# Gate folded into the attention steps, first batch routed while the second runs, two fixed tiles of the first token's expert, last dense block by output tile

## The diff under test

The router's work on x moves into the attention steps: each step also turns one 128 by 128 piece of x, in the same PSUM bank as the probabilities, copies both at once, and multiplies the piece of the step before with the gate's weights. The partial logits of the four pieces of a tile are summed on VectorE. The first batch is ranked and placed in steps 30 to 38, its rows are scattered while the second batch runs, and the first expert's weights are loaded and split in steps 40 to 51. The first token's expert always gets its first two tiles from the first batch; if it has fewer than 256 tokens there, the room is padded with zero rows. The loop over units is unrolled. The last dense block computes all of its hidden chunks first and then finishes one output tile after the other; it keeps the hidden values where the gate's weights were.

```diff
+HEAD = 2
+MAXT = TJ + E - 1 + HEAD
...
+        def h2_at(b, c, a):
+
+            return w_mlp(c, 0, a) if isinstance(b, int) and b == LAST else h2T[:, c % 2, a, :]
...
-            load_chunks(e0, 0, range(HALF - 1))
-            sp.wait_ge(x_sent[0], 16 * GT)
-            load_chunks(e0, 0, (HALF - 1,))
-
-            sp.wait_ge(xin_in, 16)
+            load_chunks(e0, 0, range(HALF))
+            load_v(NSTEP // TQ - 1, 1)
             load_chunks(e0, 0, range(HALF, WCH))
             sp.wait_ge(info_ready, 1)
             n_used = sp.value_load(info[0:1, I_NU:I_NU + 1], min_val=1, max_val=E)
-            sp.wait_ge(xin_in, 32)
+            begin = sp.value_load(info[0:1, I_BEGIN:I_BEGIN + 1], min_val=JB + 1, max_val=MAXT)
             with sp.Fori(1, E) as u:
...
+            def scatter(g):
+                pool.wait_ge(slots_ready, g + 1)
+                if g == 0:
+                    pool.wait_ge(pads_zeroed, 16 * HEAD * E)
+                for j in range(g * GT, (g + 1) * GT):
+                    pool.indirect_dma_start(xs, bass.IndirectOffsetOnAxis(ap=xslot[:, j:j + 1], axis=0),
+                                            xnat[:, j, :], None).then_inc(x_sent[g], 16)
...
+            for unit in range(E):
+                if 2 <= unit:
+                    if unit + 1 < E:
+                        sum_parts(unit + 1, (unit + 1) % 2)
+                    if unit == E - 1:
+                        scatter(0)
+                        pool.wait_ge(x_sent[0], 16 * GT)
+                    spread_means(unit, unit % 2)
+                if unit < E - 2:
+                    for e in {0: (0, 1, 2), 1: (3,)}.get(unit, (unit + 2,)):
+                        for n in range(HEAD):
+                            pool.dma_start(xs[e * ROOM + n * P:e * ROOM + (n + 1) * P, :], zeros[:]).then_inc(pads_zeroed, 16)
+
+            for c in range(HALF, WCH):
+                pool.wait_ge(w_hi_ready, c + 1)
+                pool.wait_ge(w_ready, c)
+                G.tensor_tensor(wx[:, 0, 1, c * CHUNK:(c + 1) * CHUNK], raw[:, c % RAWS, :],
+                                wx[:, 0, 0, c * CHUNK:(c + 1) * CHUNK], ALU.subtract).then_inc(w_ready, 1)
+
+
+            pool.wait_ge(w_ready, WCH)
+            pool.wait_ge(xin_in, 16 * HEAD)
...
+            def logits_at(r):
+                tile, chunk = r // (TQ * KD) * TQ + r % TQ, r // TQ % KD
+                return ps[:, 6 + (r + 1) % 2, L0 + (tile // 2 * KD + chunk) * E:L0 + (tile // 2 * KD + chunk + 1) * E]
...
+                if 2 <= n < NSTEP + 5:
+                    wait(pe, pT_copied, n - 3)
+                    if n < NSTEP + 2:
+                        pe.wait_ge(probs_ready, 2 * (n - 1))
+                        flat = pr[:, (n - 2) % 3].rearrange("p h c -> p (h c)")
+                        for k in range(3):
+                            last = pe.transpose(ps[:, 4 + n % 2, k * P:(k + 1) * P], flat[:, k * P:(k + 1) * P], ident[:])
+                    if n >= 5:
+                        r = n - 5
+                        pe.wait_ge(x_ready, r + 1)
+                        tile, chunk = r // (TQ * KD) * TQ + r % TQ, r // TQ % KD
+                        last = pe.transpose(ps[:, 4 + n % 2, 3 * P:4 * P], xnat[:, tile, chunk * P:(chunk + 1) * P], ident[:])
                     last.then_inc(probs_turned, 1)
 
                 if n >= 3:
-                    c, r = count - 3, n - 3
+                    pe.wait_ge(pT_copied, n - 2)
+                    wait(pe, x_ready, min(n - 4, NSTEP))
+                if n == EXTRA_RANKS:
+                    ranks(0)
+                if n >= 6:
+                    if n == 6:
+                        pe.wait_ge(small_in, 64)
+                    r = n - 6
+                    mm(logits_at(r), pT[:, (n - 3) % 2, 3 * P:4 * P], wg[:, r // TQ % KD, :], start=True, stop=True).then_inc(logits_done, 1)
...
+            for n in range(NSTEP + 6):
+                step(n)
+                if n == NSTEP - 2:
+                    pe.wait_ge(k_copied, 4 * (NSTEP // TQ))
+                    pe.wait_ge(blocks_maxed, 2 * (NSTEP // TQ))
+                    turn_x(0)
+
+            pe.wait_ge(means_copied, NSTEP // TQ)
+            pe.wait_ge(masked, 2 * NSTEP)
+            up(0, 0, lambda: ranks(1))
             turn_x(1)
             turn_h(0)
+            up(1, 0)
+            down(0, 0)
+            turn_h(1)
+            turn_x(2)
             pe.wait_ge(info_ready, 1)
             last_tile = pe.value_load(info[0:1, I_LAST:I_LAST + 1], min_val=TJ - 1, max_val=MAXT - 1)
             n_tiles = last_tile + 1
-            with pe.Fori(1, MAXT) as i:
+            with pe.Fori(HEAD, MAXT) as i:
                 with pe.If(i < n_tiles):
                     up(i, ordinal(i))
                     turn_x(i + 1)
...
+            def last_block(b):
+                pe.wait_ge(x2_split, JB * (b + 1))
+                for c in range(FC):
+                    gate_and_value(b, c)
+                for t in range(JB):
+                    pe.wait_ge(y2_copied, JB * (b - 1) + t + 1)
+                    for c in range(FC):
+                        if t == 0:
+                            pe.wait_ge(h2_split, FC * b + c + 1)
+                        hi, lo = w_mlp(c, 2, 0), w_mlp(c, 2, 1)
+                        hh, hl = h2_at(b, c, 0)[:, t * P:(t + 1) * P], h2_at(b, c, 1)[:, t * P:(t + 1) * P]
+                        mm(ps[:, 4 + t, :], hh, hi, start=(c == 0), stop=False)
+                        mm(ps[:, 4 + t, :], hh, lo, start=False, stop=False)
+                        last = mm(ps[:, 4 + t, :], hl, hi, start=False, stop=(c == FC - 1))
+                    last.then_inc(y2_done, 1)
...
+                    wait(act, logits_done, n - 6)
+                    cols = slice(0 if n < NSTEP + 2 else 3 * P, 4 * P if n >= 5 else 3 * P)
+                    nc.scalar.copy(pT[:, n % 2, cols], ps[:, 4 + n % 2, cols]).then_inc(pT_copied, 1)
...
+            for n in range(NSTEP + 5):
+                step(n)
+                if 40 <= n < 48:
+                    hi_half((n - 40) // 2, n % 2)
+                if n == 44:
+                    row0 = act.value_load(e_first[0:1, 1:2], min_val=0, max_val=(E - 1) * ROOM)
+                    act.wait_ge(x_sent[0], 16 * GT)
+                    act.dma_start(xin[:], xs[bass.ds(row0, P), :]).then_inc(xin_in, 16)
+                if n == NSTEP - 1:
+                    x_hi(0)
+                    act.dma_start(xin[:], xs[bass.ds(row0 + P, P), :]).then_inc(xin_in, 16)
+                if NSTEP <= n < NSTEP + 4:
+                    split_expert(0, (HALF + n - NSTEP,))
...
+            with act.If(second > 0):
+                split_expert(1, range(WCH))
...
+            def add_chunks(g, odd):
+                dve.wait_ge(logits_done, (g + 1) * NSTEP // 2)
+                first = L0 + g * GT // 2 * KD * E
+                cols = ps[:, 7 - odd, first:first + GT // 2 * KD * E]
+                return V.tensor_reduce(rt[:, 1, g * GT + odd:(g + 1) * GT:2],
+                                       cols.rearrange("p (j c e) -> p j e c", c=KD, e=E), AX, ALU.add)
...
+            def find_best(g):
+                js = slice(g * GT, (g + 1) * GT)
                 chain(V.tensor_reduce(rs[:, 0, js], rt[:, 1, js], AX, ALU.max))
...
+            def place_first():
+                chain(V.tensor_tensor(tmp, count, e0, ALU.mult))
+                chain(V.tensor_reduce(rs[:, 2, 0:1], tmp, AX, ALU.add))
+                chain(V.tensor_scalar(rs[:, 2, 1:2], rs[:, 2, 0:1], -1.0, float(HEAD * P), ALU.mult, ALU.add))
+                chain(V.tensor_scalar(short, e0, rs[:, 2, 1:2], 0.0, ALU.mult, ALU.max))
+                V.tensor_tensor(roomd, room, short, ALU.subtract)
...
+            for n in range(NSTEP + 3):
+                if n == 30:
+                    step(n, lambda: chain(add_chunks(0, 1)))
+                elif n == 31:
+                    step(n, lambda: chain(add_chunks(0, 0)))
+                    add_bias(0)
+                elif n == EXTRA_RANKS + 1:
+                    step(n, take_first)
+                    find_xslots(0)
+                else:
+                    step(n)
+                if n == 32:
+                    find_best(0)
+                elif n == 33:
+                    choose(0)
+                    name_first()
+                elif n == EXTRA_RANKS + 2:
+                    place_first()
+                elif n == EXTRA_RANKS + 3:
+                    order_first()
+                elif 42 <= n < 50:
+                    lo_half((n - 42) // 2, n % 2)
+                if n == NSTEP - 1:
+                    x_lo(0)
+
+            add_chunks(1, 1)
+            chain(add_chunks(1, 0))
+            add_bias(1)
+            find_best(1)
+            choose(1)
+            chain(take_ranks(1))
+            find_xslots(1)
 
             dve.wait_ge(counts_done, 1)
-            chain(V.tensor_reduce(count, ps[:, 7, 0:TJ * E].rearrange("p (j e) -> p e j", e=E), AX, ALU.add))
...
+            x_lo(1)
+            h_lo(0)
```

(142 more changed lines are left out.)

354 lines of the change are left out of this document (129 added, 225 removed).

## The program it belongs to

```python
scores_l = scale * q @ k.T            # only keys within 16 positions
scores_s = scale * q @ k_sum.T + log(32)   # k_sum: maximum of each block of 32 keys
a = softmax([scores_l masked, scores_s]);  x = a @ [v, v_sum]
logits = x @ w_gate + modality_bias[modality_id]
e_idx = argmax(logits);  gate_w = softmax(logits)[e_idx]
for e in range(8):
    out[e_idx == e] = gate_w * (relu(x @ w1[e]) @ w2[e])
g = out @ w_gate2;  result = (silu(g) * (out @ w_val)) @ w_out
```

## Baseline

| | |
|---|---|
| time, median of 3 runs | 649.24 us (648.17 to 653.26) |
| profiled execution, its own time | 648.82 us |
| its span | 647.0 us |
| TensorE busy | 602.7 us (93%) |
| VectorE busy | 270.4 us (42%) |
| ScalarE busy | 222.3 us (34%) |
| GpSimd busy | 96.4 us (15%) |
| share of the chain that ended last | PE 81%, DMA 5%, DVE 5% |
| HBM traffic | 86 GB/s over the span |

### Its profile

The page is one execution under the profiler, slowest core; times in us unless marked ns, Lnnn a source line. Parts: engine busy times, 40 slices in busy tenths (PEclk is TensorE's granted clock), DMA queues, the critical chain, the costliest instruction groups (busy, mean ns, idle before and its releaser), DMA issues.

```text
span 647.0 us, 10909 instructions
## 1 busy us (share of the span) xinstructions
PE 602.7 (93%) x3089; PEld 506.7 (78%) x3090; DVE 270.4 (42%) x732; ACT 222.3 (34%) x504; POOL 96.4 (15%) x118
## 2 busy tenths in 40 slices
PE   4599999967969999999999999999999999999993
PEld 3488888966848888888878888888888888888882
DVE  3277777557742145122147554423232323222221
ACT  2387888434541244212235333212111112111111
POOL 5532331043440000200000100004000002000002
PEclk9699999967989999999999999999999999999997
DMA  7666662068493135211126333202000001000001
GB/s 158 137 162 158 167 154 62 3 243 287 148 207 108 32 111 165 97 49 49 32 86 191 118 111 97 82 1 81 17 0 1 2 0 65 0 0 0 0 0 65
DMA packets 74891, 55.74 MB, mean 86 GB/s; under 512 B 47072, under 2 KB 59632, under 8 KB 74864
## 3 DMA queue, kind: packets, MB, share of 16 engines
q1 hardware_dynamic: 67552, 39.13, 22.5%
q10 hardware_dynamic: 4320, 7.87, 3.7%
q0 software_dynamic: 2992, 8.42, 3.6%
HBM read 43.33 MB, written 12.07 MB: 86 GB/s over the span
## 4 chain that ended last, share of the span: by engine, by line
PE 81%; DMA 5%; DVE 5%; issue 2%; SPq 2%; POOL 2%; ACT 1%; ACTq 0%; DVEq 0%; POOLq 0%
PE ps L797 10%; PE ps L799 10%; PE ps L798 10%; PE ps L815 5%; PE ps L814 5%; PE ps L813 5%; PE ps L573 4%; PE ps L733 3%; PE ps L735 3%; PE ps L734 3%; PE ps L706 3%; PE ps L707 3%; PE ps L708 3%; DMA raw<-in_moe_w_dram 3%; PE ps L584 2%
## 5 line engine op out<-in xcount | busy, mean ns | idle before, releaser
L797 PE MATMUL ps<-x2T,wm 128*128 (+1 forms) x288 | 112.1, 389 | 0.5 <-issue 0.5
L799 PE MATMUL ps<-x2T,wm 128*128 (+1 forms) x288 | 112.1, 389 | 0.0
L798 PE MATMUL ps<-x2T,wm 128*128 (+1 forms) x288 | 112.0, 389 | 0.0
L1462 DVE TENSOR_TENSOR sg<-sg,ps 128x512 f32<-128x512 f32 x36 | 24.8, 688 | 100.2 <-ACT sg L1047 98.1
L797 PEld LDWEIGHTS ps<-x2T,wm 128*128 128x128 f32 x288 | 54.1, 188 | 12.1 <-issue 0.9
L798 PEld LDWEIGHTS ps<-x2T,wm 128*128 128x128 f32 x288 | 54.1, 188 | 11.2
L799 PEld LDWEIGHTS ps<-x2T,wm 128*128 128x128 f32 x288 | 54.1, 188 | 11.2
L813 PE MATMUL ps<-wm,h2T 128*128 128x512 f32 x144 | 56.8, 394 | 0.0
L1047 ACT ACTIVATE sg<-ps 128x512 f32<-128x512 f32 x36 | 21.5, 598 | 101.3 <-PE ps L799 101.3
L815 PE MATMUL ps<-wm,h2T 128*128 128x512 f32 x144 | 56.2, 390 | 0.0
L814 PE MATMUL ps<-wm,h2T 128*128 128x512 f32 x144 | 56.1, 389 | 0.0
(11 more groups left out here) (185 smaller groups left out, 1054.5 us busy)
## 6 DMA issues: line engine op xcount, KB each, us to landing
raw<-in_moe_w_dram SPq DMA_DIRECT2D x24, 512.0 KB, 6.2
xin<-x_in_slots ACTq DMA_DIRECT2D x16, 256.0 KB
y_sorted<-ysb ACTq DMA_DIRECT2D x14, 256.0 KB, 2.1
qn<-in_q_dram SPq DMA_DIRECT2D x16, 192.0 KB, 3.4
kn<-in_k_dram SPq DMA_DIRECT2D x16, 192.0 KB, 3.1
vm<-in_v_dram SPq DMA_DIRECT2D x16, 192.0 KB, 3.7
raw<-in_moe_w_gate_dram SPq DMA_DIRECT2D x12, 256.0 KB, 3.0
raw<-in_moe_w_val_dram SPq DMA_DIRECT2D x12, 256.0 KB, 3.5
```

The source lines that it names most:

```text
L797: mm(o, hi, xh, start=(kk == 0), stop=False)
L798: mm(o, hi, xl, start=False, stop=False)
L799: last = mm(o, lo, xh, start=False, stop=(kk == KD - 1))
```

## Measured

The kernel now needs 2.9% less time.

The changed kernel takes 631.7 us, median of 4 runs (629.21 to 633.4), against 649.84 us before (648.17 to 653.26). The ratio is 0.971, with a 95% interval of 0.966 to 0.976: 18 us less. The profiled execution took 631.88 us.

A forecast was written before the change was run, and what follows sets the result against it. TensorE was taken as nearly the only bound where the change acts. From 649.2 us, 13 for routing and 5 for the end were subtracted, giving 631 us, 8 times in 10 between 623 and 640 us.

The forecast's parts named there:

- 13 us from routing: From 128 to 200 us: of some 26 us idle and slow clock, about 13 are won by routing the first batch inside the steps.
- 5 us from the end: Kernel end: by output tile only one copy and one store follow the last matmul, 5 us won.
- 26 us between 128 and 200 us: TensorE before the change: 14.9 us idle plus about 11 us of slow clock at 0.81, together some 26 us.
- The 4 us left to the clock: Routing stretch after the change: the slow clock still takes 4 us of the 26.
- the idle time that stays: Second batch's scatter, load of tile 2 and its split still end some 8 us after the first two tiles' matmuls.
- One step of the mechanism: After attention: the second batch's scatter, six issues and a landing, runs under the first two tiles, about 20 us of matmuls.
- folding the gate in moves work: Attention steps: turning x and gate products are 48 + 48 small matmuls that existed before; folding them in adds none.
- The rival: Attention steps: longer chain adds 0.4 us to each of 48, 19 us in all, giving 650 us; no separate chance given.
- The claim that the second expert's weights can be split later: Expert stage: the weights of the first expert's successor are split later, beside running tiles; no size of its own.

## Looking back

### Why the prediction was right in its sum and wrong in its terms

The prediction was 631 us and the kernel takes 631.7. The sum was 13 us from routing and 5 us from the end. The total was hit by luck: two terms were too large, a gain at the start and a loss ahead of the dense stage were missing, and the errors cancelled. **The main cause is the one it named first, the routing moved into the attention steps**: by the traces it gives about 10 of the 18 us, and the first expert product starts at 131.97 us instead of 147.56. This part is read off two traces and was not isolated by a run. The terms read as follows.

**Routing: 13 us forecast, about 10 in the traces.** The prediction put 26 us between 128 and 200 us down to idle time and a slow clock, and expected 13 back. By the same reckoning the changed kernel has 10.9 us idle instead of 14.9, and 4.3 us of slow clock (0.07 of 61.1) instead of 10.9: 10.6 us won, nearly two thirds of it from the clock. The 4 us left to the clock were forecast rightly; the idle time that stays was put at 8 us and is 10.9. Waits for tiles 2 and 3, 2.8 and 1.8 us, are less than the 8, but a stop ahead of the tiles was not foreseen. The last piece of x waits 3.16 us behind a cast on ScalarE that waits for a weight chunk, and from 132 to 136 us, behind that stop, the clock is 0.65. Taking the cast out of the way gave 629.3 us, little: the wait came back as 5.6 us for the choice of experts. That choice is slowed on VectorE, by operations that take 2.2 to 2.3 us instead of 0.2 beside GpSimd's subtractions. Moving those subtractions to VectorE, alone, gave 630.7 us, since there the ranks had to wait for TensorE. So by these two traces each of the two hold-ups hides the other; what both together are worth is open.

**One step of the mechanism was not new.** The prediction said that the second batch's scatter now runs under the first two tiles. In the kernel before, the first expert product already started at 147.6 us, inside that scatter (144.6 to 159.0 us). What the change took away is the stretch between the last attention step and this product: 17.1 us before, with TensorE busy 10.6 us at a clock of 0.63 on the gate's products and the ranking, and 6.9 us after. When the two tiles were made to wait for the second scatter, and all else of the change stayed, the kernel took 652.8 us, 21 us more, with the first product at 153.85 us, later than in the kernel before. That shows that the overlap is needed; it does not price what the change added.

**A term was missing: the start, 6 to 8 us.** The prediction said that folding the gate in moves work, and looked at the steps only from 32 us on. In the kernel before, TensorE was busy 16.7 of the first 32 us. It waited until 23.5 us for GpSimd's sums of the second unit's values, because the product for the next unit's block means stood in the second step of a unit, ahead of further steps in program order. The change moves this product to the unit's last step, and the prediction gave that no time. Moved alone in the kernel before, it gives 644.4 us against 650.4; put back alone in the changed kernel, it gives 639.9 us against 631.7. It is over a third of the 18 us.

**The end: 5 us forecast, 2.4 to 3.1 in the traces.** The prediction took the output copy at 634.09 us for the first thing behind the last matmul. It belongs to the first of four output tiles, and TensorE worked on the other three until 636.0 us. A second wave of copy and store ended the kernel, but 2 us of the wait for it lay under matmuls. The step that failed was to measure a tail from a copy and not from the end of TensorE's last matmul. With the last block put back to its old order the kernel took 635.3 us, 3.6 us more by the medians, and its last block took 3.1 us longer by its trace.

**A loss was missing: 3.0 us between the experts and the dense stage.** The lead shrinks there from 17.5 to 14.5 us. TensorE has 2.01 us of issue ahead of the first dense product, where it had 0.48, and the clock of the next 4 us is 0.57 instead of 1.00. All kernels built on the changed one have 1.96 to 2.01 us there, with the old last block too; the kernel before, and it with the block means moved, have 0.48 and 0.52. So it comes with the change, and neither from the last block nor the block means. In no trace does TensorE wait for another engine there. Why it stands still longer no run tested, and the cause stays open. The clock is a part of its own: with the block means put back it stayed at 1.00 behind a stop of 1.96 us.

**The rival did not come.** The prediction feared 0.4 us more in each of 48 steps, 19 us in all. From the third to the 48th copy of probabilities it is 99.0 us before and 100.9 after, 1.9 us more, with nine more pieces of x turned and their gate products inside; TensorE is busy 94.5 of the 96 us up to 128 us. The claim that the second expert's weights can be split later holds too: they are cast in pairs beside tiles 2 and 3, where in the kernel before ScalarE waited for chunks until 187.25 us with tile 2's relu behind it, and TensorE stood still for 5.4 us.

So: about 7 us start, 10 routing, 2.5 end, minus 3, which is the 17 us between the two spans.

### What to carry to other kernels

Look at the first slices of a profile before pricing a change that reorders a pipeline: a product that feeds the next unit can stall the start if it stands ahead of this unit's steps (here 6.4 us). Measure a tail from the end of the last matmul, and ask which output the first copy behind it belongs to. Before crediting a change with an overlap, look in the trace of before whether the overlap is there already; a run that takes it away from the changed kernel prices the overlap, and not the change. When a wait is removed and the time stays, look for a second wait of the same length on the other side of the same hand-over before calling the first one harmless.

### What the runs showed of the hardware

In the traces of the changed kernel and of the same with ScalarE's cast moved back, five of seven VectorE operations on 128x48 values with two inputs in SBUF took 1.78 to 2.34 us beside GpSimd's 128x1024 subtractions, the other two 0.39 and 0.21 us; without the subtractions they took 0.21 us. Reductions with one input took 0.20 us in either case. GpSimd needed 9.87 us for four subtractions, 2.5 us each, so the small operation waited for most of a large one. The Trainium skill, SBUF — State Buffer, section "SBUF: two separate sides", says that a VectorE operation with two SBUF inputs and a GpSimd operation that reads SBUF take a shared pair of ports by an exclusive lock, and that the loser waits for the whole instruction. The five long operations here agree with it, at 1.8 to 2.3 us for 0.2 us of work; in the two short ones little or no wait shows.

A short stop of TensorE can cost more than its own length, through the clock. Behind 2.01 us without a matmul the granted clock of the next 4 us was 0.57, nearly the 1.2 GHz level, and matmuls that came every 0.23 us came every 0.43; about 1.5 us of the lead went that way. It is not so each time: of six kernels with a stop of 1.96 to 2.01 us at this place, five show 0.57 to 0.59 behind it, and the one with the block means put back shows 1.00. Behind 0.48 us at the same place the clock stayed at 1.00, the 2.4 GHz level.
